# Reordering the first eleven periods of an attention and two-layer pipeline, and moving weight splits between periods

**Trace summary.** How to read it: one execution, slowest core, us unless ns; L and a number is a source line. 1 busy time by engine, 2 the same in 40 slices (tenths; PEclk the granted TensorE clock), 3 DMA queues, 4 the chain that set the end, 5 groups by cost and what they waited for, 6 DMA issues and landing times.

```text
span 904.9 us, 15455 instructions
## 1 busy us (share of the span) xinstructions
PE 889.4 (98%) x5646; PEld 831.8 (92%) x5646; DVE 507.4 (56%) x1017; ACT 500.9 (55%) x997; POOL 202.5 (22%) x199
## 2 busy tenths in 40 slices
PE   8989999999999999999999999999999999999998
PEld 6878899999999999999999989999899998999997
DVE  4776865535445445331113688576576576576565
ACT  4566645455444545421232788666576566566665
POOL 9652452443424343211543000000000000000000
PEclk9999999999999999999999999999999999999999
DMA  5775423233232332203310600200200200200001
GB/s 137 190 197 137 105 63 93 67 80 73 54 97 57 78 82 55 66 14 96 118 62 14 235 1 1 70 1 1 70 0 0 70 0 0 70 0 0 35 1 36
DMA packets 52005, 57.09 MB, mean 63 GB/s; under 512 B 25201, under 2 KB 35930, under 8 KB 51946
## 3 DMA queue, kind: packets, MB, share of 16 engines
q1 hardware_dynamic: 51658, 56.10, 22.4%
q10 hardware_dynamic: 288, 0.20, 0.1%
HBM read 37.16 MB, written 9.49 MB: 52 GB/s over the span
## 4 chain that ended last, share of the span: by engine, by line
PE 85%; DVE 1%; ACT 1%; issue 0%; POOL 0%; POOLq 0%; DVEq 0%
PE M_ps L725 8%; PE M_ps L727 8%; PE M_ps L726 8%; PE S_ps L818 5%; PE S_ps L817 5%; PE S_ps L816 5%; PE O_ps L790 4%; PE O_ps L788 4%; PE O_ps L789 4%; PE M_ps L790 4%; PE M_ps L788 4%; PE M_ps L789 4%; PE M_ps L735 3%; PE M_ps L737 3%; PE M_ps L736 3%; PE T_ps L817 2%
## 5 line engine op out<-in xcount | busy, mean ns | idle before, releaser
L725 PE MATMUL M_ps<-x,w_h 128*128 128x288 f32 x576 | 171.2, 297 | 0.5 <-DVE m_tmp L917 0.5
L726 PE MATMUL M_ps<-x,w_l 128*128 128x288 f32 x576 | 169.6, 294 | 0.0
L727 PE MATMUL M_ps<-x,w_h 128*128 128x288 f32 x576 | 169.6, 294 | 0.0
L725 PEld LDWEIGHTS M_ps<-x,w_h 128*128 128x128 f32 x576 | 108.1, 188 | 2.3 <-DVE m_tmp L917 0.7
L726 PEld LDWEIGHTS M_ps<-x,w_l 128*128 128x128 f32 x576 | 108.2, 188 | 0.1
L727 PEld LDWEIGHTS M_ps<-x,w_h 128*128 128x128 f32 x576 | 108.1, 188 | 0.0
L1200 ACT ACTIVATE away<-rest 128x384 f32<-128x384 f32 x96 | 50.5, 526 | 98.9 <-DVE rest L995 98.9
L852 DVE TENSOR_REDUCE neg_max<-S_ps 128x1 fp32r<-128x192 f32 (+4 forms) x160 | 71.1, 483 | 59.3 <-PE S_ps L624 59.1
L1306 POOL TENSOR_TENSOR h_l<-h_f,h_h 128x288 fp32r<-128x288 f32 x48 | 39.7, 826 | 224.0 <-ACT h_h L1133 224.0
L917 DVE TENSOR_TENSOR m_tmp<-M_ps,m_tmp 128x288 f32<-128x288 f32 x48 | 21.9, 457 | 118.3 <-PE M_ps L727 118.2
L1105 ACT ACTIVATE pt_h<-T_ps 128x448 fp32r<-128x448 f32 (+1 forms) x88 | 44.2, 502 | 73.1 <-PE T_ps L674 72.6
(11 more groups left out here) (132 smaller groups left out, 2285.0 us busy)
## 6 DMA issues: line engine op xcount, KB each, us to landing
qk_hl<-qk_hm SPq DMA_DIRECT2D x64, 144.0 KB, 2.5
qk_raw<-qT SPq DMA_DIRECT2D x32, 144.0 KB, 2.9
qk_raw<-kT SPq DMA_DIRECT2D x32, 144.0 KB, 3.2
w_raw<-w SPq DMA_DIRECT2D x12, 384.0 KB, 4.6
y_d<-y_out SPq DMA_DIRECT2D x32, 144.0 KB, 1.8
y_raw<-y_d SPq DMA_DIRECT2D x6, 768.0 KB, 4.7
out<-o_out SPq DMA_DIRECT2D x17, 256.0 KB, 2.1
win_raw<-w_in SPq DMA_DIRECT2D x16, 256.0 KB, 6.9
```

The lines of the kernel that those rows point to most:

```text
L725: mm(o, w_h, x_h, start=k == 0, stop=False)
L726: mm(o, w_l, x_h, start=False, stop=False)
L727: last = mm(o, w_h, x_l, start=False, stop=k == KM - 1)
```

**Old kernel.**

| | before |
|---|---|
| median of three runs | 906.62 us (904.78 to 908.18) |
| the profiled execution's own time | 906.71 us |
| its span | 904.9 us |
| TensorE matmul, busy | 889.4 us (98%) |
| VectorE, busy | 507.4 us (56%) |
| ScalarE, busy | 500.9 us (55%) |
| GpSimd, busy | 202.5 us (22%) |
| TensorE on the chain of waits that ended last | 85% |

**Task.**

```python
def _attn_ref(q, k, v):
    scores = scale * np.matmul(q, k.transpose(0, 1, 3, 2))      # (4, 8, 576, 64)
    mask = pos[:, None] // 64 >= pos[None, :] // 64
    scores = np.where(mask, scores, -1000000000.0)
    scores = scores - np.max(scores, axis=-1, keepdims=True)
    attn = np.exp(scores)
    attn = attn / (np.sum(attn, axis=-1, keepdims=True) + 1e-09)
    return np.matmul(attn, v).astype(np.float32)

def _moe_ref(x, w1, w2, w3, w_out):                             # x: (2304, 512)
    h = np.maximum(np.maximum(x @ w1, x @ w2), x @ w3)          # (2304, 768)
    return (h @ w_out).astype(np.float32)

def _moe2_ref(x, w_in, w_out):
    h = x @ w_in                                                # (2304, 2048)
    g = h * np.cos(h)
    return (g @ w_out).astype(np.float32)
```

**Patch.** In the bare periods TensorE does "x2" before "vA". VectorE does the inverse and the low part of the normalised pair ahead of "s4", and the sums ahead of the weight pieces. ScalarE does the high part between "x2" and "x3", and takes the outputs ahead of the weight pieces. The weight pieces, which were split in periods 9 to 13, are split in periods 7 to 13 with other counts. The broadcast of the inverses of item 9 is a step at the end of period 12 (LAG 3) instead of one at the start of period 13 (LAG 4).

```diff
--- before.py
+++ after.py
@@ -87,24 +87,25 @@
 
 LAG = {"x1": 1, "x2": 1, "x3": 1, "x4": 1, "vA": 2, "vB": 2, "vC": 2, "vD": 2, "take": 2, "sum": 2, "inv": 3, "inv_out": 3,
        "inv_in": 4, "norm0": 5, "norm1": 4, "norm_high": 4, "norm_low": 4, "split": -1, "load": -1, "load_v": 0, "split_v": 1,
-       "sums": 2, "inverse": 3, "spread": 3, "norm": 3, "high_soon": 3, "low_soon": 3}
+       "sums": 2, "inverse": 3, "spread": 3, "norm": 3, "high_soon": 3, "low_soon": 3, "inv_soon": 3}
 
 
 TURNED = H
 SOON = TURNED - 1
+NEXT = TURNED + 1
 SQUARE = 32
 LAG = {"full": LAG, "bare": LAG}
 PE_PERIOD = {
-    "bare": ["s1", "s0", "x1", "vA", "x2", "s4", "x3", "x4", "vB", "m", "vC", "vD"],
+    "bare": ["s1", "s0", "x1", "x2", "vA", "s4", "x3", "x4", "vB", "m", "vC", "vD"],
     "full": ["vA", "s1", "vB", "s0", "x1", "x2", "vC", "vD", "G1", "x3", "s4", "G3", "x4", "m", "G2"],
 }
 DVE_PERIOD = {
-    "bare": ["s1", "s0", "s4", "inverse", "spread", "norm", "norm_low", "W1", "low_soon", "x1", "x2", "x3", "x4", "W2", "sums"],
+    "bare": ["s1", "s0", "inverse", "norm_low", "s4", "spread", "norm", "low_soon", "sums", "W1", "W2"],
     "full": ["s0", "inv", "norm1", "norm0", "x1", "s1", "norm_low", "G1", "x2", "s4", "x3", "G3", "W1", "G2",
              "x4", "W2"],
 }
 ACT_PERIOD = {
-    "bare": ["x1", "x2", "x3", "norm_high", "x4", "m", "W1", "W2", "take", "high_soon"],
+    "bare": ["x1", "x2", "norm_high", "x3", "x4", "m", "high_soon", "take", "W1", "W2"],
     "full": ["W1", "x1", "x2", "norm_high", "take", "G1", "x3", "split", "G3", "m", "x4", "W2", "G2"],
 }
 POOL_PERIOD = {
@@ -113,7 +114,7 @@
 }
 SP_PERIOD = {
     "bare": ["load", "copy_k", "W1", "copy_q", "W2", "load_v"],
-    "full": ["inv_in", "load", "G1", "sum", "inv_out", "copy_q", "W1", "load_v", "W2", "copy_k", "G3", "m", "G2"],
+    "full": ["inv_in", "load", "G1", "sum", "inv_out", "copy_q", "W1", "load_v", "W2", "copy_k", "G3", "m", "G2", "inv_soon"],
 }
 
 G_SLOTS = [0] * 11 + [5, 5, 5, 6, 5, 5, 5, 5] + [6, 5, 6, 5, 6, 5, 6, 5] + [6, 5, 6, 5, 5, 5, 5, 5, 5]
@@ -136,7 +137,7 @@
 N_WIDE = 6
 LATER = 16
 
-W_SPLIT = {9: (0, 1, 2), 10: (3,), 11: (4, 5, 6, 7, 8, 9), 12: (10, 11, 12, 13, 14, 15, 16),
+W_SPLIT = {7: (0,), 8: (1,), 9: (2, 3), 10: (4, 5), 11: (6, 7, 8, 9, 10), 12: (11, 12, 13, 14, 15, 16),
            13: (17, 18, 19, 20, 21, 22, 23)}
 W_LOADS = {3: (0,), 4: (1,), 5: (2,), 6: (3,), 7: (4,), 8: (5,), 9: (6, 7), 10: (8, 9), 11: (10, 11, 12, 13),
            12: (14, 15, 16, 17)}
@@ -525,7 +526,7 @@
                     sum_in(n)
                 elif name == "inv_out" and n % 2 and n >= TURNED:
                     inv_out(n)
-                elif name == "inv_in" and n % 2 and n >= TURNED:
+                elif (name == "inv_in" and n % 2 and n > NEXT) or (name == "inv_soon" and n == NEXT):
                     inv_in(n)
                 elif name == "weights":
                     load_wide(n)
```

**Forecast.** TensorE, busy for 98% of the span, was taken as the bound. Winning 3.2 + 1.1 + 1.7 = 6.0 us and losing 4.0 us gave 2 us net: 904.5 us, range 900.5 to 908.5.

**Effect.** Run time stayed within half a per cent, up by 0.43%.

| | before | after |
|---|---|---|
| median of 20 runs each | 906.81 us (904.24 to 912.26) | 910.20 us (906.17 to 914.36) |
| ratio after/before | | 1.0043 (95% interval 1.0031 to 1.0055) |
| profiled execution, span | 904.9 us | 909.6 us |
| TensorE matmul, busy | 889.4 us | 891.1 us |
| VectorE / ScalarE, busy | 507.4 / 500.9 us | 509.9 / 499.9 us |

A forecast was written before the change was run, and what follows sets the result against it.

The forecast's parts named there:

- The waits for the sums go: TensorE's idle time in the first eleven periods: 3.2 us of waiting in four places for the transposed sums should go.
- The wait for the outputs goes: TensorE's single wait of 1.1 us for the outputs taken by ScalarE should go.
- The 1.7 us of low clock come back: Two 5 us stretches around the longest sums wait: lowered TensorE clock costs about 1.7 us, which should be won back.
- The normalised low part between the maxima costs 2 us: VectorE, between row maxima of "s0" and "s4": three odd periods may lose 0.4 to 1.0 us each, about 2 us.
- The weight pieces ahead of the maxima cost 2 us: Weight splits, 0.63 us each, ahead of the next period's maxima: periods 7 to 10 lose another 2 us by estimate.
- The strongest way to the other side: Odd periods each lose over 1 us, weights over 3 us, one wait drops the clock: 909 us; slower by over 0.5%: 0.10.
- The broadcast's new place does nothing: Broadcast last in SyncE's period 12 instead of first in period 13: queue order unchanged, so given nothing.

**Why the prediction was wrong.**

The prediction was 904.5 us, 2 us faster, with a range up to 908.5 us; the kernel took 910.2 us. The main cause: weight pieces now stand in front of the next period's row maxima on VectorE, and TensorE waits for these maxima at its step "s4", a part of the scores. With the pieces moved to period 10 and later, and nothing else changed, the same lists took 902.7 us, ratio 0.9959 to the kernel before. The pieces in periods 7 to 9 thus turned a gain of 0.4% into a loss of 0.4%.

**"The waits for the sums go": right.** TensorE waited 3.2 us for transposed sums before and not at all after. That this part of the change is good by itself is shown by the 902.7 us.

**"The wait for the outputs goes": wrong, 1.1 us.** It was 1.14 us before and 0.94 us after. ScalarE's copy (0.65 us) starts when the last values of period 10 are done, and the first values of period 11 come directly behind them, with no scores in between as in the bare periods. Pieces were only part of this wait: with the copy ahead of everything else but the maxima it was still 0.94 us.

**"The 1.7 us of low clock come back": wrong sign.** The prediction took the low clock to go with the waits. In the profiled executions the half clock of these periods cost 2.4 us after and 1.5 us before. The mean clock of the runs fell too, from 0.9978 to 0.9959, worth about 1.5 us; how much of that arose in the reordered periods is not shown. In the profile of the kernel after, 1.5 us of low clock lie near 417 us, behind a wait for GpSimd that is 1.74 us long in both kernels and was followed by full clock before. Whether a wait of 1.4 to 2.7 us is followed by the lower clock differed from execution to execution: after 1.43 us it fell, after 2.65 us it stayed at 1.00. With matmuls of zeroes in place of most of the 3.85 us wait it stayed at 1.00 in the one execution profiled.

**"The normalised low part between the maxima costs 2 us": too much.** Only one wait there could be seen. In period 7 the instruction took 1.20 us and nothing waited; in period 9 it took 1.73 us and TensorE's step "m", which turns the maxima into a row, waited 0.30 us for the maxima of "s4". Putting the inverse, the high and the low part back gave 907.7 us; at most a microsecond or two hangs on them.

**"The weight pieces ahead of the maxima cost 2 us": this is the step that failed.** TensorE waited 1.10, 0.99 and 3.85 us before "s4" in periods 8, 9 and 10, 5.9 us in place of 2. Emptying periods 7 to 9 of pieces, alone, took all three waits away and made the kernel after 7.5 us faster. Three things were left out of the sum:

- A piece on VectorE needs ScalarE's half first, and that half had moved behind the copy of the outputs at the same time. So VectorE idles 0.47 us and the single piece of 0.69 us delays the maxima by 1.2 us. With both single pieces (periods 7 and 8) gone, and two still in period 9, the kernel took 905.05 us.
- The prediction took 0.63 us for a piece, from a stretch in which GpSimd was idle. Behind the sums a piece can meet GpSimd's split of the next head: two pieces took 3.44 us, and in another execution the single ones 1.52 and 1.81 us. With GpSimd held back until they were done they took 1.29 us, and the wait was 1.71 us in place of 3.85 us. The Trainium skill, "SBUF — State Buffer", section "Who interferes with whom", says that a VectorE instruction with two SBUF inputs contends with a GpSimd instruction that reads SBUF; the pieces are such instructions, and this trace agrees, with 3.44 us against 1.29 us.
- A new wait can lower the clock as an old one did. The prediction counted only what comes back, 1.7 us; behind the 3.85 us wait half clock cost 2.4 us.

Without the two pieces of period 9 the kernel took 905.85 us, without the single ones of periods 7 and 8 905.05 us, without either 902.7 us. So neither place carries the loss alone, and the intervals don't tell which weighs more. With the old order of steps the new counts cost 0.18%, since there the pieces delay the sums (waits of 0.96, 1.43 and 1.57 us), and the new order with the old counts cost 0.29%, through one wait of 4.48 us behind three pieces that took 4.04 us.

**"The strongest way to the other side", 909 us,** named the right place (weights with ScalarE's part cost over 3 us, and a wait drops the clock), but held it for unlikely. That it comes within about 1 us of the measured 910.2 us is in part luck: it also charged over 1 us to every odd period for the low part, where 0.30 us was seen.

**"The broadcast's new place does nothing": right.** By the lists, the last step of SyncE's period 12 and the first of its period 13 stand next to each other, so the queue's order is the same; no run made this edit alone.

What stays open: how the loss splits between the pieces of periods 7, 8 and 9, since GpSimd's start moves with the arrival of a load (67.67 us in the kernel after, 68.62 us in the one with the inverse, high and low part put back, whose two pieces then took 1.29 us); how often which wait is followed by the lower clock; whether the new place of the low part gains or costs, which is within a microsecond or two; and what "x2" ahead of "vA" is worth, which no run changed by itself. That the last two cost little is seen from the 902.7 us, which have both.

**What to carry to other kernels.**

Moving filler work away from in front of one consumer puts it in front of the next one in the same loop: before such a move, take the first need of what follows (here "s4" wants the maxima 2.4 us after the sums can start, and sums and maxima alone take 2.2 us) and see whether the filler fits, together with what it waits for itself. Take the length of an instruction from a stretch in which the same neighbours are active as at its new place. Where another period can hold the filler with less waiting (here four pieces in period 10, with 1.4 us for the outputs in place of 0.9), empty the tight ones entirely; here, thinning it out over more tight periods made more waits.

**What the runs showed of the hardware.**

- VectorE's tensor_tensor on two SBUF inputs (128x512) took 0.69 us alone, and two of them took 1.29 us undisturbed, 2.24 us with a GpSimd cast of 1.25 us and part of a subtraction beside them, and 3.44 us with a cast and two subtractions; three took 4.04 us in place of 1.90 us. GpSimd's subtractions grew at the same time from 1.42 to 1.72 us. A single piece that had begun 0.18 us ahead of GpSimd's cast kept its 0.69 us, and the cast took 1.51 us in place of 1.14 us.
- VectorE's tensor_scalar on 128x18 took 0.17 us when GpSimd was idle, and 1.16 us, 1.41 us and 1.42 us when one of GpSimd's subtractions of 1.4 us had begun up to 0.3 us before; each time it ended with that subtraction, to within 0.05 us. The Trainium skill, "SBUF — State Buffer", section "Who interferes with whom", has tensor_scalar among the operations that can take the shared port pair, the later one then being fully blocked; a wait of nearly a whole GpSimd instruction for so small an operation agrees with it.
- TensorE's granted clock was 0.50 (the 1.2 GHz level) from 73 to 79 us, behind an idle stretch of 3.85 us. Behind the same wait of 1.74 us near 415 us it stayed at 1.00 in the kernel before and fell to 0.50 in the kernel after, and from one execution to another it fell behind 1.43, 1.71, 1.75 and 1.93 us and stayed up behind 2.11, 2.65 and 2.70 us.
- Runs of one kernel differ in their mean granted clock (0.992 to 1.000 in the kernel before), and their times with it, by about 0.8 us for each thousandth.
